# Writing out a batch loop, moving the first batch's mean of squares to another PSUM tensor, and moving weight sums from GpSimd to VectorE

## The diff under test

There are three parts. The loop over batches 1 to 4 is written out on every engine. In batch 0 the step S writes into the banks of o (`u_ps`) after o has been copied, so step T of a later pair waits for the copies of qT alone and step O waits for `ms_used`; the first x product no longer waits for `ms_used`. The block sums of weight pairs 2 to 8 and of both parts of `w_out` are issued on VectorE; GpSimd keeps pairs 0 and 1. With it the order of splits, sums and roundings on VectorE and ScalarE is changed in batch 0, in the last batch and in two places of the second MLP.

```diff
-        def batches(eng, body):
-            body(0, 0, 0)
-            with eng.Fori(0, 2) as m:
-                body(2 * m + 1, m, 1)
-                body(2 * m + 2, m + 1, 0)
-            body(5, 2, 1)
-            body(6, 3, 0)
-            body(7, 3, 1)
+        def batches(body):
+            for b in range(B):
+                body(b, b // 2, b % 2)
...
 # GpSimd
-            for n in range(Q):
+            for n in range(POOL_W):
                 prepare_w(n)
-            for p in range(NE):
-                pool.wait_ge(e_in[p], 32)
-                sum_w(e_sum[p], pool.wait_ge, e_summed, 4 * p)
...
 # TensorE, attention, step T
                     if full and refill:
-                        pe.wait_ge(ms_used, n - sets + 1)
+                        pe.wait_ge(qT_hi_ready, n - sets + 1)
+                        pe.wait_ge(qT_copied, n - sets + 1)
...
 # step O of batch 0
                     if refill:
-                        pe.wait_ge(sq_full, n - sets + 1)
-                        pe.wait_ge(o_copied, n - sets + 1)
+                        pe.wait_ge(ms_used, n - sets + 1)
...
 # step S of batch 0
+                    pe.wait_ge(o_copied, n + 1)
                     pe.wait_ge(sq_full, n + 1)
-                    for o, tile in zip([t_ps[:, i, 0:HALF] for i in range(2)], two(use.sq[:, :])):
+                    for o, tile in zip(banks, two(use.sq[:, :])):
...
-            pe.wait_ge(ms_used, PAIRS)
             x_product_1(0, 0, 0, 0)
-            batches(pe, batch)
+            pe.wait_ge(ms_used, PAIRS)
+            batches(batch)
...
 # ScalarE
-            for step in "T0 O0 T1 S0 O1 T2 S1 O2 T3 S2 O3 X0 S3 W2 X1".split():
+            for step in "T0 O0 T1 S0 O1 T2 S1 O2 T3 S2 O3 X0 S3 X1".split():
...
-                        if at_start(b) and n + 3 < Q:
-                            round_w(n + 3)
+                        if at_start(b):
+                            for w in {0: (3,), 1: (4,), 3: (5, 6), 4: (7,), 6: (8,)}.get(n, ()):
+                                round_w(w)
...
 # VectorE
+            def sum_blocks(t, done, m):
+                a11, a12, s1, a22, s2, s3, s4 = (t[:, s, :, :] for s in range(7))
+                nc.vector.tensor_tensor(s3, a11, s1, ALU.subtract).then_inc(done, 1)
+                dve.wait_ge(done, m + 1)
+                nc.vector.tensor_tensor(s1, s1, a22, ALU.add).then_inc(done, 1)
+                dve.wait_ge(done, m + 2)
+                nc.vector.tensor_tensor(s2, s1, a11, ALU.subtract).then_inc(done, 1)
+                dve.wait_ge(done, m + 3)
+                nc.vector.tensor_tensor(s4, a12, s2, ALU.subtract).then_inc(done, 1)
...
-            for step in "T0 C0 T1 W0 G C1 N0 T2 M0 C2 N1 T3 M1 W1 C3 A1 N2 M2 X0 N3 M3 A2 X1 X2 A3 X3".split():
+            for step in "T0 C0 T1 G C1 N0 T2 W0 C2 T3 N1 M0 M1 A1 V2 C3 N2 M2 X0 N3 M3 A2 X1 X2 A3 X3".split():
                 if step[0] == "W":
                     split_w(int(step[1]))
+                elif step[0] == "V":
+                    sum_w(int(step[1]))
...
                     if n == 0 and at_start(b):
-                        split_w(2)
+                        split_w(1)
                         split_x(0, 4)
+                        sum_w(3)
                         attention("T0", 1)
...
-                    if n == 4 and at_start(b):
-                        split_w(6)
+                    if at_start(b):
+                        if n == 4:
+                            split_w(6, slice(0, 4))
+                        for w in {0: (4,), 2: (5, 6), 3: (7,), 5: (8,)}.get(n, ()):
+                            sum_w(w)
+                    if at_end(b) and n in (2, 4):
+                        sum_e(n // 2 - 1)
...
+                        if at_start(b):
+                            split_w(2)
...
+                        if n == 7:
                             split_e(0, 1)
-                        if n == 7:
+                        if n == 8:
                             split_e(1, 0)
-                        if n == 8:
-                            split_h(0, 1)
```

More of the change, by code:

```diff
@@ L432, in batch @@
                     load_pair(b + 2, 2)
-            batches(sp, batch)
+            batches(batch)
             sp.wait_ge(q_done[3], Q * B)
@@ L530, in prepare_w @@
                 pool.wait_ge(w_in[n], 32)
[L531 to L534, removed]
                 sum_w(w_sum[n], pool.wait_ge, w_summed, 4 * n)
-                if n < POOL_W:
-                    pool.wait_ge(w_summed, 4 * (n + 1))
-                    nc.gpsimd.tensor_copy(w_hi[n][:, :, :, :], w_sum[n][:, :, :, :]).then_inc(w_hi_ready, 1)
+                pool.wait_ge(w_summed, 4 * (n + 1))
+                nc.gpsimd.tensor_copy(w_hi[n][:, :, :, :], w_sum[n][:, :, :, :]).then_inc(w_hi_ready, 1)
             nc.gpsimd.memset(ident[:, :], 0.0).then_inc(ident_zeroed, 1)
@@ L585, in attention @@
                     if full and refill:
-                        pe.wait_ge(ms_used, n - sets + 1)
+                        pe.wait_ge(qT_hi_ready, n - sets + 1)
+                        pe.wait_ge(qT_copied, n - sets + 1)
                     elif isinstance(n, int) and n == PAIRS:
-                        pe.wait_ge(ms_used, PAIRS)
+                        pe.wait_ge(qT_hi_ready, PAIRS)
+                        pe.wait_ge(qT_copied, PAIRS)
                     elif not full:
@@ L755, in _ @@
             for step in "T0 O0 T1 S0 O1 T2 S1 O2 T3 S2 O3 S3".split():
-                unused = pair[3][:, 0, 0:P] if step == "S3" else pair[1][:, 0, 0:P]
+                unused = pair[0][:, 1, 0:P] if step == "S3" else pair[1][:, 0, 0:P]
                 for n in range(WARM.get(step, 0)):
@@ L762, in _ @@
             for n in range(WARM["X"]):
-                nc.tensor.matmul(pair[3][:, 0, 0:P], ident[:, :], ident[:, :], start=True, stop=True)
+                nc.tensor.matmul(pair[2][:, 1, 0:P], ident[:, :], ident[:, :], start=True, stop=True)
+            x_product_1(0, 0, 0, 0)
             pe.wait_ge(ms_used, PAIRS)
-            x_product_1(0, 0, 0, 0)
-            batches(pe, batch)
+            batches(batch)
             pe.wait_ge(ms_used, PAIRS * B)
@@ L942, in attention @@
                         act.wait_ge(x_new_ready, n - sets + 1)
-                    ms = t_ps[:, :, 0:HALF] if full else u
-                    nc.scalar.activation(halves(rinv[:, :]), ms, ACT.Ln, bias=eps_ln_col,
+                    nc.scalar.activation(halves(rinv[:, :]), u, ACT.Ln, bias=eps_ln_col,
                                          scale=2.0 ** -LN_SHIFT).then_inc(ln_ready, 1)
@@ L1021, in _ @@
             act.wait_ge(consts_ready, CONSTS)
-            for step in "T0 O0 T1 S0 O1 T2 S1 O2 T3 S2 O3 X0 S3 W2 X1".split():
+            for step in "T0 O0 T1 S0 O1 T2 S1 O2 T3 S2 O3 X0 S3 X1".split():
                 if step[0] == "X":
                     round_x(0, int(step[1]))
-                elif step[0] == "W":
-                    round_w(int(step[1]))
                 else:
@@ L1031, in _ @@
                 round_x(0, s)
+            round_w(2)
             def batch(b, m, par):
@@ L1058, in batch @@
                     copy_tu3(b, n, par)
-                    if n == 0 and at_start(b):
-                        round_x(0, 5)
-                        round_x(0, 6)
                     if more:
@@ L1072, in batch @@
                         copy_ts1(b + 1, 0, 1 - par)
+                    if n == 0 and at_start(b):
+                        round_x(0, 5)
+                        round_x(0, 6)
                     if more:
@@ L1108, in batch @@
                             round_h(0, 5)
-            batches(act, batch)
+            batches(batch)
             round_h(0, 6)
@@ L1278, in iteration @@
                 rectify(it, (1, 1, 0))
-                if fresh and it == 0:
-                    round_win(0, 2)
                 copy_s1(it, 1)
@@ L1284, in iteration @@
                 if fresh and it == 0:
-                    round_win(0, 3)
+                    round_win(0, 2)
                 for i in range(1, NP):
@@ L1298, in iteration @@
                     copy_u3(it, i)
+                    if fresh and it == 0 and i == 1:
+                        round_win(0, 3)
                     if fresh:
@@ L1361, in attention @@
                     dve.wait_ge(rsq_ready, n + 1)
-                    ms = t_ps if at_start(a) else use.u_ps
-                    nc.vector.scalar_tensor_tensor(out=halves(nt[:, :]), in0=ms[:, :, 0:HALF], scalar=EPS,
+                    nc.vector.scalar_tensor_tensor(out=halves(nt[:, :]), in0=use.u_ps[:, :, 0:HALF], scalar=EPS,
                                                    in1=halves(nt[:, :]), op0=ALU.add,
@@ L1380, in split_x, with split_w @@
                                         ALU.subtract).then_inc(x_ready, 1)
-            def split_w(n):
+            def split_w(n, s=slice(0, 7)):
                 if n < POOL_W:
@@ L1387, in split_w @@
                     dve.wait_ge(w_rounded, n - POOL_W + 1)
```

(31 more changed lines are left out.)

## The program it belongs to

```python
kv = np.einsum('bhsd,bhse->bhde', k, v)            # 8 batches, 8 heads, 576 tokens, 64
out = np.einsum('bhsd,bhde->bhse', q, kv)
rms = np.sqrt(np.mean(out * out, axis=-1, keepdims=True) + 1e-06)
x = (out / rms * g_norm)                           # then [4608, 512]
h = np.maximum(np.maximum(x @ w1, x @ w2), x @ w3) # [4608, 768]
y = h @ w_out                                      # [4608, 512]
r = np.maximum(y @ w_in, 0.0)                      # [4608, 2048]
result = (s * (r * r) + b) @ w_out2                # [4608, 512]
```

## The kernel as it stood

| what | before |
|---|---|
| time, median of 3 runs | 1436.23 us |
| the profiled execution's own time | 1437.27 us |
| its span | 1435.0 us, 24,021 instructions |
| TensorE (PE) busy | 1403.3 us, 98% of the span |
| VectorE (DVE) busy | 951.1 us, 66% |
| ScalarE (ACT) busy | 727.8 us, 51% |
| GpSimd (POOL) busy | 51.9 us, 4% |
| mean granted clock of TensorE | 0.993 |

### One profiled run, no edit

One profiled execution on the slowest core, in us unless ns is written; L12 is line 12 of the kernel. 1 busy time (PEld: TensorE's weight loads), 2 busy tenths in 40 slices (PEclk: granted clock), 3 DMA queues, 4 the chain that ended last, 5 costly groups with the idle time before them and its releaser, 6 DMA issues.

```text
span 1435.0 us, 24021 instructions
## 1 busy us (share of the span) xinstructions
PE 1403.3 (98%) x8732; PEld 1310.0 (91%) x8732; DVE 951.1 (66%) x1544; ACT 727.8 (51%) x1306; POOL 51.9 (4%) x52
## 2 busy tenths in 40 slices
PE   7889999999999999999999999999999999999999
PEld 5889998999999999999889889898998989899897
DVE  4787767676767778888947374563878557484652
ACT  4656564555555535455736354453655426263450
POOL 5320000000000030000000000000000000000000
PEclk9999999999999999999999999999999999999999
DMA  8422322313232044544311201011341221303112
GB/s 226 105 83 68 108 86 67 109 61 89 84 99 62 25 144 170 216 157 144 147 44 45 88 22 66 37 51 63 98 153 39 96 74 58 107 35 120 51 37 66
DMA packets 124831, 129.19 MB, mean 90 GB/s; under 512 B 52033, under 2 KB 88897, under 8 KB 124737
## 3 DMA queue, kind: packets, MB, share of 16 engines
q1 hardware_dynamic: 121536, 126.77, 27.3%
q10 hardware_dynamic: 3200, 1.18, 0.3%
HBM read 85.46 MB, written 42.47 MB: 89 GB/s over the span
## 4 chain that ended last, share of the span: by engine, by line
PE 60%; DVE 3%; issue 0%; ACT 0%; DVEq 0%
PE pair L779 23%; PE pair L567 10%; PE pair L859 9%; PE pair L858 9%; PE pair L857 9%; DVE block_sb L1794 1%; DVE win_lo L1532 0%; DVE y_lo L1563 0%; DVE g_lo L1800 0%; DVE block_sb L1768 0%; DVE h_sum L1480 0%; DVE wo_lo L1808 0%; DVE win_sum L1525 0%; DVE win_sum L1523 0%; ACT u_sb L1230 0%
## 5 line engine op out<-in xcount | busy, mean ns | idle before, releaser
L567 PE MATMUL pair<-x_hi,w_hi 128*128 128x288 f32 x1008 | 305.8, 303 | 16.0 <-ACT tu L974 2.9
L567 PE MATMUL pair<-x_lo,w_hi 128*128 128x288 f32 x1008 | 299.3, 297 | 0.0
L567 PE MATMUL pair<-x_hi,w_lo 128*128 128x288 f32 x1008 | 298.2, 296 | 0.0
L779 PE MATMUL pair<-y_hi,win_hi 128*128 128x384 f32 x672 | 226.0, 336 | 2.6 <-ACT s_sb L1214 1.5
L779 PE MATMUL pair<-y_hi,win_lo 128*128 128x384 f32 x672 | 225.6, 336 | 0.0
L779 PE MATMUL pair<-y_lo,win_hi 128*128 128x384 f32 x672 | 225.4, 335 | 0.0
L859 PE MATMUL pair<-wo_hi,g_lo 128*128 128x512 f32 x576 | 224.9, 391 | 0.0
L858 PE MATMUL pair<-wo_lo,g_hi 128*128 128x512 f32 x576 | 224.7, 390 | 0.0
L857 PE MATMUL pair<-wo_hi,g_hi 128*128 128x512 f32 x576 | 224.1, 389 | 0.1
L567 PEld LDWEIGHTS pair<-x_hi,w_hi 128*128 128x128 f32 x1008 | 190.7, 189 | 23.2 <-ACT tu L974 5.6
L567 PEld LDWEIGHTS pair<-x_hi,w_lo 128*128 128x128 f32 x1008 | 191.6, 190 | 0.0
(11 more groups left out here) (153 smaller groups left out, 2066.4 us busy)
## 6 DMA issues: line engine op xcount, KB each, us to landing
y_raw<-y_scratch SPq DMA_DIRECT2D x12, 1536.0 KB, 6.7
h_scratch<-h_sb SPq DMA_DIRECT2D x24, 576.0 KB, 3.3
h_raw<-h_scratch SPq DMA_DIRECT2D x6, 2304.0 KB, 8.9
y_scratch<-y_sb SPq DMA_DIRECT2D x12, 768.0 KB, 4.8
part_scratch<-out_sb SPq DMA_DIRECT2D x36, 256.0 KB, 2.0
out_sb<-part_scratch SPq DMA_DIRECT2D x36, 256.0 KB, 2.7
out_dram<-out_sb SPq DMA_DIRECT2D x36, 256.0 KB, 2.3
q_in<-in_q_dram SPq DMA_DIRECT2D x60, 144.0 KB, 2.6
```

The lines of the kernel that those rows point to most:

```text
L567: mm = nc.tensor.matmul(bank, w[:, kt, :], m[:, kt, :], start=start and kt == 0 and n == 0, stop=kt == kts - 1 and n == 2, skip_group_chec ...
L779: mm = nc.tensor.matmul(bank, wt[i][:, w, kt, :], mt[:, m, kt, :], start=start and kt == 0 and n == 0, stop=stop and kt == KH - 1 and n == ...
```

## Timing with the edit

Run time went up by 0.73%.

The changed kernel takes 1447.84 us (median of 4 runs, 1445.91 to 1448.96) against 1436.26 us of the kernel before beside it: the ratio is 1.0073, with a 95% interval of 1.0061 to 1.0086. It is slower by 10.5 us by the ratio and by 11.6 us between the medians, where 1430.2 us and a gain were forecast. The profiled run is the fastest of the four: 1445.91 us, its span 1444.1 us, against 1435.0 us before. VectorE is busy 961.4 us (951.1 before), GpSimd 10.3 us (51.9 before).

A forecast was written before the change was run, and what follows sets the result against it. The prediction took TensorE, busy 98% of the span, to bound the kernel. Its terms: 1436.2 - 3 (start) - 3.5 (loop) + 0.5 (VectorE's added work) = 1430.2 us, range 1425.5 to 1434.2 us.

The forecast's parts named there:

- I charge 0.5 us: VectorE's added block sums, about 10 us around batch 0 and 4 us in the last, mostly fit slack: 0.5 us lost.
- The start: Before and in batch 0: step T stops waiting for normalization, the second x product starts earlier, about 3 us gained.
- The loop: At the loop's second pass, 240 to 260 us: writing out removes the issue gap and slower matmuls, about 3.5 us gained.
- The way to the other side: First and last batches: VectorE's added 14 us delay bank-freeing adds, outweighing 6.5 us gained; about 1441 us; chance of slower 0.06.

## Review

### Why the prediction was wrong

**The main cause.** The change made the kernel 0.7% slower (1447.84 us; 10.5 us by the ratio) because VectorE, which takes its instructions in order, got the block sums of seven weight pairs and of w_out to do besides the adds that free TensorE's PSUM banks. With all these sums back on GpSimd, and the rest of the change kept, the kernel took 1436.29 us (ratio to before 0.9994, changed kernel 1.0073). With the weight pairs alone back it took 1440.88 us (about 7.0 us less than changed, by the ratios). With the sums of w_out left on VectorE but issued one weight pair later it took 1442.34 us (about 5.3 us less).

**The step that failed: "I charge 0.5 us" for VectorE's added work.** The prediction let most of this work fit into VectorE's idle time or be paid back by a GpSimd that no longer disturbs VectorE. With all sums back on GpSimd the time fell by some 11 us (by the ratios), so the term was mis-sized by about that much. VectorE was in fact paid back in busy time (see below); but the prediction went by the busy share of a stretch, and two things happened that the share does not tell.

- In the last batch the first sum of w_out waits for the load of w_out. On GpSimd such a wait held up nothing (GpSimd stood idle for 430.65 us ahead of it); on VectorE it stood 4.82 us at the head of the queue, with the add behind it for which TensorE then waited 4.06 us; the clock from 520 to 540 us fell from 1.00 to 0.83. That stretch, from the nineteenth store of h to the last, grew from 89.61 to 96.01 us, and fell to 90.37 us when the sums came later, with the same work. The prediction counted the passes (some 4 us; they are eight of 0.56 us) and never asked what they wait for.
- The weight pairs' sums are 28 passes of 0.42 us in bursts of four or eight, 24 of them in batch 0 and four just ahead of it. TensorE's idle time between 40 and 60 us went from 2.6 to 5.0 us. In the five traced runs with these sums on VectorE the third store of h, which ends batch 0, came between 124.36 and 128.82 us; in the two with them back on GpSimd and the rest of the change kept, at 119.61 and 119.67 us. Whether their place in VectorE's queue or their amount costs is not shown: with two of the six bursts moved it was 85.1 us from the second x product to that store, for 84.1, 86.9 and 87.1 us in three traces with the bursts where the change put them.

**The start: a gain of about 3 us was forecast, and none of it reached the end of batch 0.** That the third and fourth pair's first step would stop waiting for the normalization was right: the waits of 3.27 and 2.61 us are gone. But the change also moved the end of the first pair's normalization behind the split of a weight, two copies and a step of the second pair on VectorE, where it ran beside GpSimd's rounding of another weight (its last pass took 2.11 us there, and 0.82 us when the old order was put back), and put a burst of sums ahead of the last copy of o; TensorE waited 5.56 us there and the second x product came 1.39 us earlier only. With these orders put back it came 4.25 us earlier than before the change, at 37.45 us, but in that run's trace batch 0 still ended at 124.36 us (124.41 in the changed kernel), with TensorE's clock at 0.90 for 0.94. With the sums on GpSimd the end of batch 0 does not follow its start either: four traced runs began the second x product between 39.77 and 42.77 us and ended batch 0 between 119.61 and 120.34 us. The prediction passed the gain straight on to the end. What sets the end of batch 0 in all these runs is not shown; in the changed kernel and the kernel before no wait of TensorE or VectorE between 40 and 125 us is for a load. No run took the moved mean of squares back alone, so what it is worth by itself was not measured.

**The loop: about 3.5 us were forecast. The gap closed as forecast, but part of the gain is given back later.** Between the stores of h that end batch 0 and batch 2, both traced runs with the loop take 130.5 or 130.6 us, the seven without it 126.6 or 126.7 us. Written out alone, on the kernel before, it gave 1434.06 us against 1437.63 us (ratio 0.9979, interval 0.9968 to 0.9991), 3.0 us by the ratio; in that run's trace the later batches are 1.5 us longer than before the change. Put back into the changed kernel the loop made them 2.0 us shorter and did not show in the median (1447.12 us), whose runs scatter by 7 us. Why the later batches differ is not shown.

**A term that was left out:** the new places of the splits and roundings of w_in in the second MLP. From the last store of h to the end six traced runs with the new places take 883.2 or 883.3 us, the three with the old ones 880.7 to 881.2 us.

**The way to the other side** that the prediction named, VectorE's work delaying the adds in the first and last batches, is what happened; it got a chance of 0.06 and a time of 1441 us, still without the wait for the load.

**What VectorE was paid back.** The sums are 28 passes of 0.42 us and eight of 0.56 us, about 16 us, but VectorE is busy only 6.0 us longer with them than with all of them back on GpSimd (961.4 for 955.4 us): without GpSimd beside them, its other passes are shorter. A sum over h in the last batch took 2.17 us while GpSimd summed w_out, and 1.35 us in the changed kernel. The Trainium skill says on its page "SBUF — State Buffer" (Summary: rules for kernel authors) that of a VectorE operation with two SBUF inputs and a GpSimd operation that reads SBUF the second to issue blocks until the first is done. The trace agrees: 0.82 us more on VectorE, and passes of GpSimd of 2.01 us where others of the same size took 1.01 us. So work on GpSimd is not free for VectorE, but here it was far cheaper than the same work in VectorE's queue: 1436.29 us for the kernel, not 1447.84 us.

### What to carry to other kernels

Before moving work to another engine, look at what it waits for and at what stands behind it in the new queue: a wait that an idle engine absorbs becomes a stall of everything that the busy engine still has to issue (4.82 us here, with VectorE busy 9.38 us of 20). Price such work at the place where it is put, by the next instruction there that someone waits for, and not by the busy share of the stretch alone. And follow a gain through the stages behind it before it is counted: here an earlier start did not end batch 0 earlier, and the closed gap of the loop came back in part as longer batches.

### What the runs showed of the hardware that was not expected

- Behind several gaps of TensorE, none over 2.0 us, its clock fell, and stayed low for a while although it was busy. In the run with the start's order put back, TensorE was busy 0.51, 1.08 and 0.82 us of three windows of 2 us; the granted clock is 1.00, 0.88 and 0.50 in them, and 0.50, the level of 1.2 GHz, in the next windows, although TensorE is busy throughout (the longest idle time before a matmul there is 1.98 us):

```profile
48.00:50.00 2.00, 0.51 (x4) 0.27 (x3) 1.25 (x3) 1.41 (x3) 0.00 (x0) 1.00 0.00 0
50.00:52.00 2.00, 1.08 (x6) 0.84 (x6) 2.00 (x3) 2.00 (x4) 0.00 (x0) 0.88 0.00 0
52.00:54.00 2.00, 0.82 (x3) 0.85 (x4) 2.00 (x5) 1.65 (x3) 0.00 (x0) 0.50 0.00 0
54.00:56.00 2.00, 2.00 (x10) 1.72 (x11) 2.00 (x3) 0.05 (x1) 0.00 (x0) 0.50 0.00 0
56.00:58.00 2.00, 2.00 (x24) 1.77 (x25) 0.73 (x2) 1.94 (x3) 0.00 (x0) 0.50 0.00 0
```

- One program does not get the same clock in every run. The changed kernel and the one with the sums of w_out one weight pair later are the same code up to the last batch, yet between 8 and 10 us the granted clock is 1.00 in the trace of the first and 0.50 in that of the second, behind a wait of TensorE for a load of 1.38 and of 1.94 us, and batch 0 ends at 124.41 and 128.50 us:

```profile
8.00:10.00 2.00, 1.82 (x19) 1.59 (x19) 0.46 (x1) 0.85 (x3) 0.51 (x1) 1.00 0.98 214
...
8.00:10.00 2.00, 2.00 (x20) 1.76 (x18) 0.00 (x0) 0.00 (x0) 0.42 (x1) 0.50 1.04 219
```

  The Trainium skill's page "TensorE: Matmul & The Clock Gate" (Part 1: The HAM clock gate (the "warmup" mystery)) says that how many matmuls run at the low level at the start differs from run to run of one kernel. These two traces agree in kind. The times go with the mean clock: the changed kernel with the loop put back ran from 1445.27 us, at 0.994, to 1452.23 us, at 0.988, and the one with all sums on GpSimd from 1432.28 us, at 0.998, to 1440.60 us, at 0.994.
- The start of a loop's second pass costs about 4 us in its stretch of this kernel: TensorE waits 2.7 us for issue and the granted clock of that window is 0.91 (130.5 for 126.6 us over the stretch).
